# Attention ahead of two MLP layers: the place of a V product's copy and sum in the orders of ScalarE and DVE

**Profiler page.** One profiled execution on the slowest core, in us unless ns is written; L12 is line 12 of the kernel. 1 busy time (PEld: TensorE's weight loads), 2 busy tenths in 40 slices (PEclk: granted clock), 3 DMA queues, 4 the chain that ended last, 5 costly groups with the idle time before them and its releaser, 6 DMA issues.

```text
span 816.6 us, 14970 instructions
## 1 busy us (share of the span) xinstructions
PE 776.9 (95%) x4368; PEld 730.6 (89%) x4368; DVE 732.6 (90%) x843; ACT 614.6 (75%) x1257; POOL 616.1 (75%) x575
## 2 busy tenths in 40 slices
PE   4899999999999999999999999998999999999997
PEld 4799999999988988999999999987888999999995
DVE  3688889888886999999799889999999999998996
ACT  2688888888886677766667676787878778777774
POOL 2556686677624999998699879989987777776774
PEclk8899999999999999999999999999999999999999
DMA  7637556565620232000000002222101001001001
GB/s 197 160 83 182 144 123 170 138 147 128 135 60 1 78 104 78 2 1 1 0 0 0 0 1 78 78 78 78 53 1 40 1 1 39 0 0 39 0 0 39
DMA packets 35753, 50.13 MB, mean 61 GB/s; under 512 B 3840, under 2 KB 20480, under 8 KB 35712
## 3 DMA queue, kind: packets, MB, share of 16 engines
q1 hardware_dynamic: 35712, 49.63, 23.5%
HBM read 26.42 MB, written 3.15 MB: 36 GB/s over the span
## 4 chain that ended last, share of the span: by engine, by line
PE 35%; POOL 16%; DVE 11%; issue 3%; ACT 2%; POOLq 0%; DVEq 0%; ACTq 0%
DVE t_d L895 7%; PE bank L540 6%; PE bank L541 6%; PE bank L539 6%; POOL t_u L1017 4%; POOL t_g L1020 4%; POOL g_lo L1037 3%; PE bank L566 3%; PE bank L568 3%; PE bank L567 3%; PE bank L574 3%; PE bank L575 3%; PE bank L576 3%; POOL w_b L1055 2%; DVE t_g L898 2%
## 5 line engine op out<-in xcount | busy, mean ns | idle before, releaser
L1037 POOL TENSOR_TENSOR g_lo<-t_g,g_hi 128x384 fp32r<-128x384 f32 x128 | 131.9, 1031 | 71.7 <-ACT g_hi L719 71.7
L885 DVE RECIPROCAL t_d<-t_d 128x384 f32<-128x384 f32 x64 | 162.6, 2541 | 8.7 <-ACT t_d L698 8.5
L895 DVE RECIPROCAL t_d<-t_d 128x384 f32<-128x384 f32 x64 | 162.3, 2537 | 1.3 <-POOL t_d L1029 1.3
L800 DVE TENSOR_SCALAR_CACHE_REDUCE prob<-ps_s 128x768 f32<-128x768 f32 x96 | 91.7, 955 | 23.9 <-PE ps_s L440 20.4
L719 ACT ACTIVATE g_hi<-t_g 128x384 fp32r<-128x384 f32 x128 | 66.8, 522 | 55.3 <-DVE t_g L898 52.9
L541 PE MATMUL bank<-x_hi,w_b 128*128 (+1 forms) x320 | 108.0, 337 | 0.0
L540 PE MATMUL bank<-x_lo,w_b 128*128 (+1 forms) x320 | 107.9, 337 | 0.0
L539 PE MATMUL bank<-x_hi,w_b 128*128 (+1 forms) x320 | 107.9, 337 | 0.0
L606 ACT ACTIVATE prob<-prob,nmax 128x768 f32<-128x768 f32 x96 | 90.4, 942 | 12.3 <-DVE prob L800 12.3
L811 DVE TENSOR_TENSOR pt_lo<-ps_t,pt_hi 128x384 fp32r<-128x384 f32 x160 | 81.5, 550 | 12.4 <-ACT pt_hi L624 11.7
L624 ACT ACTIVATE pt_hi<-ps_t 128x384 fp32r<-128x384 f32 x160 | 70.0, 491 | 28.7 <-PE ps_t L455 28.3
(11 more groups left out here) (123 smaller groups left out, 2305.5 us busy)
## 6 DMA issues: line engine op xcount, KB each, us to landing
w_raw<-moe_w_in_dram SPq DMA_DIRECT2D x32, 256.0 KB, 2.7
w_raw<-moe_w_out_dram SPq DMA_DIRECT2D x32, 256.0 KB, 2.7
q_raw<-q_dram SPq DMA_DIRECT2D x8, 384.0 KB, 4.2
k_raw<-k_dram SPq DMA_DIRECT2D x8, 384.0 KB, 4.6
qb<-q_hi SPq DMA_DIRECT2D x16, 192.0 KB
qa<-q_hi SPq DMA_DIRECT2D x16, 192.0 KB
qb<-q_lo SPq DMA_DIRECT2D x16, 192.0 KB
kb<-k_hi SPq DMA_DIRECT2D x16, 192.0 KB
```

The costliest lines, as they stand in the source:

```text
L800: nc.vector.tensor_scalar(prob[:, t % 3, :].rearrange("p (o k) -> p o k", o=2), ps_s[:, t % 2, :, 0:HALF], MASKED, FAR, ALU.min, ALU.min, ...
L885: nc.vector.reciprocal(t_d[:, j, :], t_d[:, j, :]).then_inc(rc_ok, 1)
L895: nc.vector.reciprocal(t_d[:, j, :], t_d[:, j, :]).then_inc(rc_ok, 1)
L1037: tt(g_lo[:, f % 4, :], t_g[:, f % 2, :], g_hi[:, f % 4, :].bitcast(F32), ALU.subtract).then_inc(gl_ok, 1)
```

**Timings so far.**

| | before |
|---|---|
| median of 3 runs | 818.8 us |
| the profiled execution | 818.42 us |
| its span | 816.6 us |
| TensorE matmul busy | 776.9 us (95%) |
| TensorE weight load busy | 730.6 us (89%) |
| DVE busy | 732.6 us (90%) |
| ScalarE busy | 614.6 us (75%) |
| GpSimd busy | 616.1 us (75%) |

**Task.**

```python
q_bits = (np.einsum('bhsd,dk->bhsk', q, proj) > 0)      # k_bits likewise
mask = q_bucket[:, :, :, None] == k_bucket[:, :, None, :]
scores = scale * np.matmul(q, k.transpose(0, 1, 3, 2))
scores = np.where(mask, scores, -1000000000.0)
scores = scores - np.max(scores, axis=-1, keepdims=True)
attn = np.exp(scores)
attn = attn / (np.sum(attn, axis=-1, keepdims=True) + 1e-09)
x = np.matmul(attn, v)                                  # heads side by side: 1536 x 512
h = x @ w_in;   x = (h * np.tanh(softplus(h))) @ w_out  # layer 1
h = x @ w_in;   out = (P(h) / Q(h)) @ w_out             # layer 2, its own weights
```

**Change tried.** In `head` of ScalarE the copy `out_part` now stands ahead of the exponential of tile t + 2, and in `head` of DVE the sum `out_sum` stands ahead of the row maximum of tile t + 2, and of the bucket bits. No instruction is added or removed, and no other engine's order changes.

```diff
             def head(i, s):                                 # ScalarE
                 for t in range(QT):
                     high_probs(i, s, t)
+                    if t == 2 and not first(i, s):
+                        out_part(*before(i, s), 1)
+                    if t == 5:
+                        out_part(i, s, 0)
                     ahead(exp, i, s, t + 2)
                     if last(i, s) and t == 0:
...
                     if last(i, s) and t == 4:
                         act.wait_ge(c_act, 2)
                         first_front(0, 0)
-                    if t == 2 and not first(i, s):
-                        out_part(*before(i, s), 1)
-                    if t == 5:
-                        out_part(i, s, 0)
                     if (s, t) in ((0, 3), (1, 4)) and not opening(i):
                         out_high(i - 1, s)
...
             def head(i, s):                                 # DVE
                 for t in range(QT):
+                    if t in (0, 3) and not first(i, s):
+                        out_sum(*before(i, s), t // 3)
                     ahead(row_max, i, s, t + 2)
                     if (t, s) in ((4, 0), (0, 1)) and not (isinstance(i, int) and i == PAIRS - 1):
                         bucket_bits(i + 1, s)
-                    if t in (0, 3) and not first(i, s):
-                        out_sum(*before(i, s), t // 3)
                     if t == s + 1 and not opening(i):
                         normalise(i - 1, s)
                     if t != AWAY:
                         low_probs(i, s, t)
```

**After the run.** Change in run time: -0.67%.

| | before | after |
|---|---|---|
| median | 818.8 us (817.13 to 820.35, 5 runs) | 813.19 us (811.42 to 814.94, 5 runs) |
| ratio after to before | | 0.9933, 95% interval 0.9911 to 0.9955 |
| the profiled execution's span | 816.6 us | 812.0 us |
| first to last copy of a V product (32 copies) | 37.6 to 258.0 us: 220.4 us | 37.1 to 253.4 us: 216.3 us |
| last copy to the end of the span | 558.6 us | 558.6 us |

The kernel is 5.6 us faster (0.7%). The two profiled executions differ by 4.6 us: 4.1 us of it lies inside attention, 0.5 us ahead of its first copy, and nothing behind it. TensorE's granted clock was 1.00, the level of 2.4 GHz, in the stretch from 37 to 253 us of both. Ahead of it the two differ: from 10 to 20 us it was 0.72 before and 1.00 after, so the 0.5 us need not come from the change.

A forecast was written before the change was run, and what follows sets the result against it. In attention TensorE, DVE and ScalarE all run close to full, with DVE setting the pace at the head boundary examined; half of at most 5.0 us was taken, 818.8 - 2.3 = 816.5 us, range 812.8 to 820.3 us.

The forecast's parts named there:

- the 5.0 us that the prediction had called the most: Attention: 0.16 us back at each of 31 places, 5.0 us at most, much like the 4.6 us of all stalls.
- the wait for the sum is what the change releases: Attention: the next chunk's product waits until the sum frees its bank; TensorE's matmuls stood 4.6 us for it, 14 times.
- only 0.16 of the 0.43 us at a head boundary would come back: Next transposes, at 169.87, follow DVE's low part ending 169.73, so only DVE's 0.16 us gap before the row maximum returns.
- a place brings 0.16 us, and only half of the 31 places anything: Attention's V products: 5.0 us at most, halved to 2.3 us, since nothing comes where TensorE's own order holds product or transposes.
- a limit by DVE: Head boundary: DVE's low part sets the pace of the next transposes; its only gap is 0.16 us before the row maximum.
- ScalarE could lose by standing in line for the product: Attention: copy waits for product, exponential and next high part slip; 0.2 us at 15 places, 821.8 us; slower by over 0.2%: 0.17.
- the copy would be ready in time for the earlier sum: Head boundary: product ends about 166.26, a copy of 0.48 us ends near 166.8, ahead of the row maximum at 167.12.
- the gain passes to the end: All of attention lies ahead of the MLP layers, so its gain of 2.3 us reaches the end of the kernel.

**Why the prediction was right in direction and too small in size.**

The prediction was 816.5 us, from 812.8 to 820.3, with faster by over 0.2% as the likeliest outcome (0.56). Measured were 813.19 us, 5.6 us faster instead of 2.3: inside the range, near its lower end, but beyond the 5.0 us that the prediction had called the most.

**The main cause.** A V product cannot start until DVE's sum has emptied the one bank that it is added up in. Before the change the sum stood behind a row maximum of 0.96 us, and TensorE's matmuls idled 4.6 us for it, 14 times, its weight loads 9.0 us; after the change neither waits for it at all, and the kernel is 5.6 us faster. Runs moved that one wait from three sides. With the sum of the first chunk later still, TensorE's wait grew by 17.0 us and the time by 18.8 us. With three of TensorE's own transposes put into the gap instead, and DVE and ScalarE untouched, the wait fell to 1.7 us and the time by 1.1 us (0.2 to 2.1). With the earlier copy and sum for the first chunk alone the time fell by 3.1 us, for the second alone by 3.0 us.

**That the wait for the sum is what the change releases: right.** It was named first, with its 4.6 us, and it is gone from the profile.

**That only 0.16 of the 0.43 us at a head boundary would come back, since DVE sets the pace there: wrong, and this is the step that failed.** It argued that the next transposes, at 169.87, had waited for the end of DVE's low part at 169.73. They had not. That row holds two instructions of about half a microsecond, one for each bank, and the transposes into the first bank need the first one only, done near 169.2. What held the transposes was TensorE's own late product: in the kernel before its weight loads run on behind one another without a gap, from the product to the second bank's transposes.

```profile
168.74 0.65 PEld L475 LDWEIGHTS ps_o<-pt_hi,va 128*128 128x128 f32 x4 [0.75 <-DVE x_f L820]
...
169.37 0.43 PEld L428 LDWEIGHTS ps_r<-tab,rwide 128*128 128x128 f32 x3
...
169.77 0.69 PEld L455 LDWEIGHTS ps_t<-tab,prob 128*128 128x128 f32 x6
```

After the change they start at 167.42, while the low part runs from 166.81 to 167.83, and that step between transposes fell from 3.07 to 2.48 us, by 0.59 us. The 0.16 us taken for DVE's gap therefore sized the wrong thing; a kernel in which only TensorE's order was changed was faster, which gaps of DVE cannot explain.

**That a place brings 0.16 us, and only half of the 31 places anything: the price was the same error, the half was near.** (The change moves 30 sums, two for each head after the first, and 31 copies; so it is 30 places.) A pair of heads has four of them. At two the matmuls had stood idle, 0.43 and 0.21 us in the pair looked at, and there the steps between transposes fell by 0.59 and 0.48 us, more than the idle time. At the other two the matmul row shows no idle time (the weight loads' shows 0.21 us at one of them), and the steps fell by 0.16 and 0.09 us. (At the last of these the sum passed the bucket bits too; no run moved it past them alone.) So two of four places brought 1.07 of the 1.32 us won in a pair. The forecast had too low a price for them and nothing in its sum for what is given back (below); these two errors pull opposite ways, and that it came as near as it did is in part luck. The spacing of matmul starts shows why the idle time is too small a measure. Before the change the product started 0.77 us after the last score matmul (167.97 to 168.74), after it 0.17 us (166.16 to 166.33): 0.60 us lost, where the row says 0.43, because the earlier matmul counts as busy for another 0.34 us while the next could already have entered. The Trainium skill says something like it of a whole kernel: by "Perfetto Trace Analysis", section "Identifying the Most-Contended Engine", matmul busy share is no good measure of how close a kernel is to roofline, since matmuls are pipelined, and the weight loads' share is better. Of one wait this trace agrees with the first half, 0.43 against 0.60 us; that the weight loads are the better measure it does not show, since their idle time at that place is 0.75 us, about as far above 0.60 as the matmuls' is below.

**What took part of the gain back.** Of 1.3 us won in the pair looked at, 0.9 us returned. The transposes now wait for the low part, in the pair looked at three times before they enter the second bank and twice before the first: TensorE's weight loads 5.5 us in 26 places, where it had been 0.3 us in one. In that pair the steps between transposes grew by 0.2 to 0.3 us at four places, and such a wait stands at each of the four: of 0.15 or 0.16 us at three of them, and 0.43 us at the fourth, where DVE's low part had itself waited 1.15 us for ScalarE's high part. The prediction foresaw a limit by DVE and was right that one is there. It shows at the very next transposes already. After the change the weight loads ahead of the first bank run as follows, the second row 0.56 us behind the first, where it was 0.40 us before (169.37 to 169.77).

```profile
166.85 0.42 PEld L428 LDWEIGHTS ps_r<-tab,rwide 128*128 128x128 f32 x3
...
167.41 0.31 PEld L455 LDWEIGHTS ps_t<-tab,prob 128*128 128x128 f32 x3
```

The low part's first half runs from 166.81 and by our estimate ends near 167.36 (0.55 us for one such instruction), just ahead of the second row. So DVE takes a share of the gain back; it does not stand in place of it.

**That ScalarE could lose by standing in line for the product: true as an event, false as a loss.** In attention it now waits 0.15 to 0.2 us for the product before most copies, 5.4 us in all against 1.8. But it had slack: its wait for the transposes fell from 28.3 to 19.6 us. ScalarE's new order by itself left the time as it was (818.98 against 819.14 us).

**That the copy would be ready in time for the earlier sum: right, and more important than the prediction made it.** DVE's new order by itself, with the copy still behind the exponential, made the kernel 9.8 us slower (828.95 us). DVE stood idle 22.1 us for the copy, and the row maximum, the exponential and the low part behind it came late. In these runs the two moves are worth something only together.

**That the gain passes to the end: right.** From the last copy to the end both traces have 558.6 us.

**What to carry to other kernels.**

Where one engine works through a single accumulator bank, try whatever empties that bank ahead of work that has slack, here a row maximum issued two tiles ahead of its use; move the whole chain that feeds it together, since moving its last link alone makes an engine that keeps to the written order stand idle (here -5.6 us together, +9.8 us for one, 0.0 for the other). Size such a wait by the distance between the starts of the instructions around it, in comparison with the same place where nothing waits, not by its idle time. And before a merged row is read as one dependency, look at how many instructions it holds, and which of them the next engine needs.

The Trainium skill has a remedy of another kind in "Perfetto Trace Analysis", section "Matmuls": independent groups of matmuls should rotate through different PSUM banks, so that emptying one overlaps the next. Attention here has given out all eight banks (four to the scores, two to the transposes, one to the V product, one to the bucket bits and the inverse row sums), so this was not tried, and no run here shows what it would bring.

**What the runs showed of the hardware that had not been expected.**

- An idle time of the matmul row understates what TensorE loses: 0.43 us of idle time before a product went with 0.60 us lost by the starts. In the kernel with the sum later still, 17.0 us more of idle matmuls went with 18.8 us more of time.
- Order alone, with no instruction added or taken away, shifted the time by -5.6 us (30 DVE sums of 0.55 us earlier, their copies too), +9.8 us (the sums earlier without the copies) or +18.8 us (15 sums later). In the last case that is more than the 15 sums themselves take, about 8 us.
- Executions differ ahead of attention's first copy, which started at 36.0 to 38.8 us in the eight traces. Differences of about one microsecond between two spans say nothing by themselves. The stretch from the first to the last copy leaves this part out: with TensorE's order alone it is 1.0 us shorter (220.4 to 219.4), for a median 1.1 us lower, where the span is 2.6 us shorter. For the whole change it is no better a guide than the span: 4.1 and 4.6 us, for 5.6 us between the medians.
